# Attention scores over 64 rows on two halves of the array, with keys and queries turned before they are split

## The diff under test

The scores are no longer one product over 128 rows (the high and the low part stacked). The two halves of the array each hold 64 rows, the head dimension: the lower half meets the keys of one tile, the upper half those of the next, 512 columns each into two banks, and the ninth key tile goes alone, 128 columns, on one half. Three products are made (high by high, low query by high key, high query by low key) where four were before. Keys and queries are turned raw, as float32, one block of each per slot, 64 rows at a time on two halves; ScalarE then copies the high part from PSUM and VectorE subtracts for the low part. GpSimd no longer splits them; it adds the query pairs, written twice, and takes over the addition of the output halves from VectorE. The probabilities are turned by 64 queries on each half of the array, in rounds of five and four key tiles, where there were three rounds of three. The lag from scores to turning is three tiles with four buffers, where it was two with three. In the diff the functions that are replaced are left out; they stand in the kernel above.

```diff
-    LAG = 2
+    KSPLIT = 5
+    LAG = 3
+    PB = 4
...
-            ident_r = sb("ident_r", [P, P], f32r)
-            q_sum = sb("q_sum", [P, QT, D])
-            k_split = sb("k_split", [P, 2, KT, 2, D], f32r)
-            q_split = sb("q_split", [P, QT, 3, D], f32r)
+            q_sum = sb("q_sum", [P, QT, 2, D])
-            k_t = sb("k_t", [P, 2, S], f32r)
-            q_t = sb("q_t", [P, 2, QT + 1, P], f32r)
-            probs = sb("probs", [P, 3, S])
-            neg_max = sb("neg_max", [P, 3])
-            exp_sum = sb("exp_sum", [P, 3])
-            exp_inv = sb("exp_inv", [P, 3])
+            kq = [sb("kq_hi", [P, KT, 3, P], f32r), sb("kq_lo", [P, KT, 3, P], f32r)]
+            q_mix = [sb("q_mix_hi", [P, 3, HALF], f32r), sb("q_mix_lo", [P, 3, HALF], f32r)]
+            probs = sb("probs", [P, PB, S])
+            neg_max = sb("neg_max", [P, PB])
+            exp_sum = sb("exp_sum", [P, PB])
+            exp_inv = sb("exp_inv", [P, PB])
-            score_ps = ps("score_ps", [P, 3, BANK])
-            ring_ps = ps("ring_ps", [P, RB, BANK])
+            score_ps = ps("score_ps", [P, 3 * BANK])
+            ring_ps = ps("ring_ps", [P, 4, BANK])
...
-            PREP_AT = {0: (0, 1, "k0 k1"), 1: (0, 1, "k2 q0"), 2: (0, 1, "q1 q2"),
-                       5: (1, 0, "k0 k1"), 6: (1, 0, "k2 q0"), 7: (1, 0, "q1 q2")}
-            PV_AT = {5: (0, 0, 0, 0, 3), 6: (0, 0, 0, 3, 6), 7: (0, 0, 0, 6, KT),
-                     8: (0, 0, 1, 0, 5), 0: (1, 0, 1, 5, KT), 1: (1, 1, 0, 0, 5), 2: (1, 1, 0, 5, KT),
-                     3: (1, 1, 1, 0, 5), 4: (1, 1, 1, 5, KT)}
+            PV_AT = {6: (0, 0, 0, 0, 5), 7: (0, 0, 0, 5, KT), 8: (0, 0, 1, 0, 5), 0: (1, 0, 1, 5, KT),
+                     1: (1, 1, 0, 0, 5), 2: (1, 1, 0, 5, KT), 3: (1, 1, 1, 0, 5), 5: (1, 1, 1, 5, KT)}
...
+            def block_parts(p, c, i):
+                query = exists(query_block(p, i)[0])
+                parts = ["k"] if exists(p + 1) else []
+                if query:
+                    parts = ["q"] + parts if (c + 1) % 2 else parts + ["q"]
+                return parts
+            def block_number(p, i):
+                return QT * (p + 1) + i
+            def block_ring(p, i):
+                return i % 2 if isinstance(p, int) and p < 0 else 1
+            KEYS_OF = ((0, KSPLIT), (KSPLIT, KT))
+            BLOCK_AT = (KT - KSPLIT) * HALF
+            def turned_probs(r):
+                begin, end = KEYS_OF[r]
+                return ring_ps[:, 2 * r:2 * r + 2, 0:(end - begin) * HALF]\
+                    .rearrange("p b (c q) -> p b c q", q=HALF)
...
+                def sum_q(p, part):
...
+                    q_of = [q_raw[:, tiles, f, :].unsqueeze(2).to_broadcast([P, count, 2, D]) for f in range(2)]
+                    nc.gpsimd.tensor_tensor(q_sum[:, tiles, :, :], *q_of, ALU.add).then_inc(q_sum_made, 1)
...
+                def add_parts(p, hd, half, normalised):
...
+                    nc.gpsimd.tensor_tensor(x_flat[own, bass.ds(p * SQ + half * NV, NV)],
+                                            o_parts[own, 0, :], o_parts[own, 1, :], ALU.add)\
...
+                LOWER, UPPER = slice(0, HALF), slice(HALF, P)
...
+                PRODUCTS = ((0, 0), (1, 0), (0, 1))
+                def scores(p, c, i):
+                    pe.wait_ge(kq_made, block_number(p, i) - Q_LEAD + 1)
                     at_least(pe, scores_drained, p * QT + i)
+                    settle()
+                    k_at = 2 * (c % 2)
+                    q_at = [m[:, i - Q_LEAD + (QT if i < Q_LEAD else 0), 1, :] for m in kq]
+                    q_mixed = [[m[:, hd:hd + 2, :].rearrange("p u q -> p (u q)") for m in q_mix] for hd in range(2)]
+                    parts = [(0, q_mixed[0]), (1, q_mixed[1])] if i == MIX else [(0 if i < MIX else 1, q_at)]
+                    steps = [(hd, q_of, *w) for hd, q_of in parts for w in PRODUCTS]
+                    steps = [(n, *step) for n, step in enumerate(steps)]
+                    end = len(steps) - 1
+                    def eight(n, hd, q_of, wq, wk):
+                        for rows, at in ((LOWER, 0), (UPPER, BANK)):
+                            last = nc.tensor.matmul(score_ps[:, at:at + BANK], q_of[wq][rows, :],
+                                                    kq[wk][rows, HEAD_BLOCKS[hd], k_at, :],
+                                                    start=(n == 0), stop=(n == end))
+                        return last
+                    def ninth(n, hd, q_of, wq, wk):
+                        rows = LOWER if hd == 0 else UPPER
+                        return nc.tensor.matmul(score_ps[:, 2 * BANK:2 * BANK + P], q_of[wq][rows, :],
+                                                kq[wk][rows, GROUP, k_at, :], start=(n == 0), stop=(n == end))
+                    if i != MIX:
+                        for step in steps:
+                            eight(*step)
+                            last = ninth(*step)
+                    else:
+                        half = len(PRODUCTS)
+                        for step in steps[:half]:
+                            last = ninth(*step)
+                        last.then_inc(mix_begun, 1)
+                        for step in steps:
+                            eight(*step)
+                        pe.wait_ge(mix_begun, p + 1)
+                        settle()
+                        for step in steps[half:]:
+                            last = ninth(*step)
                     last.then_inc(scores_made, 1)
...
+                def turn_rows(ring, at, of):
+                    for half, rows in enumerate((LOWER, UPPER)):
+                        last = nc.tensor.transpose(ring_ps[:, 2 * ring + half, at:at + HALF], of(rows),
+                                                   ident[rows, rows])
+                    return last
+                def turn_probs(pair, tile, r, buf):
+                    begin, end = KEYS_OF[r]
+                    for kt in range(begin, end):
+                        last = turn_rows(r, (kt - begin) * HALF, lambda rows: probs[rows, buf, kt * P:(kt + 1) * P])
+                    last.then_inc(probs_turned, 1)
+                def turn_block(p, c, i):
+                    ring = block_ring(p, i)
+                    k_tiles = k_raw[:, :, :, :].rearrange("p h t d -> p (h t d)")
+                    tile = query_block(p, i)[1]
+                    for n, part in enumerate(block_parts(p, c, i)):
+                        of = k_tiles[:, i * P:(i + 1) * P] if part == "k" else \
+                            q_sum[:, tile, :, :].rearrange("p u d -> p (u d)")
+                        last = turn_rows(ring, BLOCK_AT + n * HALF, lambda rows: of[rows, :])
+                    last.then_inc(kq_turned, 1)
...
+                def turns(p, c, i):
+                    pair, tile = turned_tile(p, i)
+                    number = pair * QT + tile
+                    buf = (c + i - LAG) % PB
+                    if exists(pair):
+                        pe.wait_ge(probs_made, number + 1)
+                        at_least(pe, probs_lo_made, 2 * number - 1)
+                        settle()
+                        turn_probs(pair, tile, 0, buf)
+                    if has_block(p, i):
+                        block_inputs(p, i)
+                        at_least(pe, kq_made, block_number(p, i) - (1 if isinstance(p, int) and p < 0 else 0))
+                        if exists(pair):
+                            at_least(pe, probs_lo_made, 2 * number)
+                        settle()
+                        turn_block(p, c, i)
+                        if exists(pair):
+                            turn_probs(pair, tile, 1, buf)
...
                             last = nc.tensor.matmul(o_ps[:, 0:NV],
-                                                    v_split[:, hd, kt, :, :].rearrange("p a d -> p (a d)"),
+                                                    v_split[:, hd, KEY_TILES[hd][kt], :, :].rearrange("p a d -> p (a d)"),
...
+                def slot(p, c, i):
+                    if exists(p):
+                        scores(p, c, i)
+                    turns(p, c, i)
...
+                    act.wait_ge(probs_turned, 2 * (pair * QT + tile) + r + 1)
+                    nc.scalar.activation(probs_place(probs_hi, tile, r), turned_probs(r), ACT.Copy)\
+                        .then_inc(probs_hi_made, 1)
+                def block_high(p, c, i):
+                    act.wait_ge(kq_turned, block_number(p, i) + 1)
+                    at_least(act, scores_made, p * QT + max(0, i - (QT - Q_LEAD - 1)))
+                    for of, (hi, _) in block_moves(p, c, i):
+                        last = nc.scalar.activation(hi, of, ACT.Copy)
+                    last.then_inc(kq_hi_made, 1)
...
+                def probs_low(pair, tile, r, after_block):
+                    if after_block is not None:
+                        dve.wait_ge(kq_hi_made, after_block + 1)
+                    nc.vector.tensor_tensor(probs_place(probs_lo, tile, r), turned_probs(r),
```

(181 more changed lines are left out.)

207 lines of the change are left out of this document (56 added, 151 removed).

## The computation

```python
def _attn_ref(q, k, v):                       # q, k, v: (4, 8, 1152, 64), float32
    q_pool = q.reshape(B, H, S // 2, 2, D).mean(axis=3)      # 576 queries per head
    scores = (1 / sqrt(D)) * q_pool @ k.transpose(0, 1, 3, 2)
    scores = scores - scores.max(-1, keepdims=True)
    attn = exp(scores)
    attn = attn / (attn.sum(-1, keepdims=True) + 1e-09)
    return attn @ v
def reference(...):
    x = attn_out.transpose(0, 2, 1, 3).reshape(2304, 512)
    h = x @ w_in          # 512 -> 2048
    x = (h * cos(h)) @ w_out
    h = x @ w2_in
    return where(h > 0, h, exp(min(h, 0)) - 1) @ w2_out
```

## Baseline

| | us |
|---|---|
| time, median of 3 (lowest to highest) | 1401.39 (1399.35 to 1402.38) |
| span of the profiled execution | 1397.9 |
| TensorE busy, whole span | 1345.6 (96%) |
| VectorE busy | 964.2 (69%) |
| ScalarE busy | 806.3 (58%) |
| GpSimd busy | 583.7 (42%) |
| TensorE busy from 30 to 590 us (attention) | 537.77 of 560 |
| TensorE busy from 690 us to the end (dense layers) | 695.61 of 708 |

### One profiled run, no edit

The page is one execution under the profiler, slowest core; times in us unless marked ns, Lnnn a source line. Parts: engine busy times, 40 slices in busy tenths (PEclk is TensorE's granted clock), DMA queues, the critical chain, the costliest instruction groups (busy, mean ns, idle before and its releaser), DMA issues.

```text
span 1397.9 us, 26075 instructions
## 1 busy us (share of the span) xinstructions
PE 1345.6 (96%) x8336; PEld 1275.7 (91%) x8336; DVE 964.2 (69%) x2004; ACT 806.3 (58%) x1665; POOL 583.7 (42%) x594
## 2 busy tenths in 40 slices
PE   6999999999999998799999999999999999999998
PEld 5999999999999997789999999998899999999997
DVE  5888888888888886798676777789534343433433
ACT  6989999899998896555343444455423232222322
POOL 5777777777777763672111111157311111111110
PEclk9999999999999999999999999999999999999999
DMA  3111111112111110330000000033000000000000
GB/s 119 52 51 51 51 51 53 57 51 58 52 51 51 51 47 1 106 98 23 1 0 0 0 0 0 0 91 109 28 1 23 1 23 0 23 0 23 0 23 23
DMA packets 52329, 50.34 MB, mean 36 GB/s; under 512 B 2880, under 2 KB 37696, under 8 KB 52288
## 3 DMA queue, kind: packets, MB, share of 16 engines
q1 hardware_dynamic: 52288, 49.82, 12.6%
HBM read 45.09 MB, written 4.72 MB: 36 GB/s over the span
## 4 chain that ended last, share of the span: by engine, by line
PE 49%; DVE 8%; POOL 1%; issue 1%; ACT 0%; POOLq 0%; DVEq 0%
PE y_ps L843 25%; PE h_ps L820 25%; DVE act_out L1011 3%; DVE act_out L1018 2%; POOL arg L793 1%; DVE act_out L1004 1%; DVE arg L993 1%; DVE act_out L1026 1%; ACT w_in_hi L955 0%; DVE x_lo L986 0%; POOL w_out_lo L778 0%; ACT L914 0%; DVE g_lo L1036 0%; POOL w_in_lo L778 0%; DVE stage L886 0%
## 5 line engine op out<-in xcount | busy, mean ns | idle before, releaser
L820 PE MATMUL h_ps<-x_hi,w_in_hi 128*128 128x384 f32 x768 | 259.1, 337 | 5.0 <-DVE x_lo L986 5.0
L820 PE MATMUL h_ps<-x_hi,w_in_lo 128*128 128x384 f32 x768 | 258.9, 337 | 0.0
L820 PE MATMUL h_ps<-x_lo,w_in_hi 128*128 128x384 f32 x768 | 258.4, 337 | 0.0
L367 POOL TENSOR_SCALAR probs<-probs,exp_inv 128x1152 f32<-128x1152 f32 x144 | 178.1, 1237 | 159.9 <-DVE exp_inv L561 159.9
L928 ACT ACTIVATE g_hi<-act_out 128x384 fp32r<-128x384 f32 x192 | 100.8, 525 | 245.4 <-DVE act_out L1026 204.8
L569 DVE TENSOR_SCALAR_CACHE_REDUCE probs<-score_ps 128x1152 f32<-128x1152 f32 x144 | 195.5, 1358 | 61.0 <-PE score_ps L398 57.8
L578 DVE TENSOR_TENSOR probs_lo<-ring_ps,probs_hi 128x384 fp32r<-128x384 f32 x432 | 223.3, 549 | 13.5 <-ACT probs_hi L479 10.7
L998 DVE TENSOR_SCALAR arg<-h_ps 128x384 f32<-128x384 f32 x96 | 53.5, 558 | 235.8 <-PE h_ps L820 235.8
L479 ACT ACTIVATE probs_hi<-ring_ps 128x384 fp32r<-128x384 f32 x432 | 192.2, 501 | 34.6 <-PE ring_ps L412 31.9
L412 PE MATMUL ring_ps<-ident,probs 128*128 128x128 f32 x1296 | 189.0, 280 | 13.5 <-POOL probs L367 10.1
L398 PE MATMUL score_ps<-k_t,q_t 128*128 128x384 f32 x960 | 193.2, 339 | 2.6 <-DVE probs L569 1.9
(11 more groups left out here) (69 smaller groups left out, 2747.1 us busy)
## 6 DMA issues: line engine op xcount, KB each, us to landing
k_raw<-in_k_dram SPq DMA_DIRECT2D x32, 288.0 KB, 2.8
q_raw<-in_q_dram SPq DMA_DIRECT2D x16, 576.0 KB, 4.4
v_raw<-in_v_dram SPq DMA_DIRECT2D x32, 288.0 KB, 2.8
stage<-in_moe_w_in_dram SPq DMA_DIRECT2D x32, 256.0 KB, 3.0
stage<-in_moe_w_out_dram SPq DMA_DIRECT2D x32, 256.0 KB, 2.6
out_dram<-stage SPq DMA_DIRECT2D x12, 192.0 KB, 2.1
out_dram<-stage SPq DMA_DIRECT2D x12, 128.0 KB, 2.3
out_dram<-stage SPq DMA_DIRECT2D x12, 64.0 KB, 1.8
```

Of the source, the lines that this page charges most:

```text
L367: nc.gpsimd.tensor_scalar(probs[:, r, :], probs[:, r, :], exp_inv[:, r:r + 1], 1.0, ALU.mult, ALU.mult).then_inc(probs_made, 1)
L820: last = nc.tensor.matmul(h_ps[:, j % HR, 0:TB], w_in[w][:, c, j * P:(j + 1) * P], x_split[x][:, c, :], start=(i == 0), stop=(i == len(ste ...
```

## On the chip

New time over old: 0.9777, so faster.

The changed kernel takes 1370.15 us (median of 4, 1369.18 to 1371.21) against 1400.92 us before: ratio 0.9777, 95% interval 0.9763 to 0.9791, 31 us less. Its profiled execution spans 1367.8 us.

A forecast was written before the change was run, and what follows sets the result against it. TensorE bounds the attention, then VectorE: 3.44 instead of 3.72 us per tile gives 40 us back over 144 tiles, less 2 or 3 for start and end, dense layers unchanged. Predicted 1363 us, 1338 to 1392; faster 0.86.

The forecast's parts named there:

- TensorE bounds the attention before: Attention of the kernel before: TensorE busy 439 of 450 us, 3.63 of 3.72 us per tile; VectorE 3.24, ScalarE 3.32.
- The halves overlap, in scores and turns: TensorE, per tile: scores fall from 1.13 to 0.84 us (0.93 with mixed tile), turns of probabilities from 0.95 to 0.5.
- the other way (no overlap, 1440 us): Array halves do not overlap: scores 1.6 us, turns 0.95, TensorE 4.0 us per tile, about 1440 us; chance of slower 0.10.
- The forecast of 0.28 us per product: Score product on TensorE: 512 columns on both halves at once, then 128 on one, about 640 columns or 0.28 us.
- TensorE's 2.75 us per tile: TensorE's need per tile after the change, about 2.75 us, a little more for changes of array mode; before, 3.63.
- Then VectorE is the limit, near 3.3 us per tile: After the change VectorE limits the attention, near 3.3 us per tile, with ScalarE near 3.1.
- 3.44 us per tile in all: Attention time per query tile after the change, taken as 3.44 us where it was 3.72.
- The terms given for VectorE: Per tile: probabilities' low halves 1.5 instead of 1.65 us, output additions of 0.32 lost, key and query low halves 0.42 gained.
- The longer lag makes the waits for normalised probabilities mostly go: Attention pipeline: with a lag of three tiles and four buffers, these waits should mostly go; no separate size given.
- 40 us given back: Attention: 144 tiles at 3.44 instead of 3.72 us give 40 us back.
- 2 or 3 us lost at start and end: A longer start and end of the attention pipeline costs 2 or 3 us.

## Afterwards

### Why the prediction was right

The main cause: TensorE's work per tile shrank because two matmuls over 64 rows run side by side on the two halves of the array, and VectorE, next in line, had been relieved enough to let the tile follow. Neither is enough alone. With both matmuls of each score product on the same half (half of the scores are then copies) the changed kernel took 1448.4 us, with both turns of each pair on the same half 1432.5 us, both slower than the 1401 us before. With the additions of the output halves put back on VectorE it took 1410.9 us, a little slower than before as well (ratio 1.0065, 1.0038 to 1.0091). The additions moved to GpSimd in the kernel before, where TensorE was busy 98% of the time, brought 4 us of the 31. The longer lag and GpSimd's relief from splitting keys and queries were not tried alone in the kernel before. TensorE's idle time bounds them there: 11 of the 450 us from 100 to 550 us, about 13 us over the 144 tiles (an estimate from these two numbers), so the 31 us needed less busy time of TensorE.

The steps one by one:

- TensorE bounds the attention before: right. VectorE's relief of 2.8 us per pair of heads bought 0.3 us there.
- The halves overlap, in scores and turns: right, and the other way (no overlap, 1440 us) falls; it was priced too low, since the scores alone on one half gave 1448 us. A score product (two matmuls of 512 columns and one of 128) takes 0.35 us; on one half the two alone take 0.47. The forecast of 0.28 us per product was too low: it counted the columns of the busier half at the rate of the old matmuls. A pair of 64-query turns takes 0.06 us, 0.13 on one half. TensorE's 2.75 us per tile was therefore too small. Where it waits for nothing, a tile takes it 3.13 us with eight products with the values (scores start at 338.19 and 341.32 us), 3.38 with ten (352.27 and 355.65), and the mixed tile 2.7 (345.03 to 347.70); four, four and one of them make 28.7 us per pair, 3.2 per tile. That is as much as VectorE needs, so this error of 0.45 us did no harm.
- Then VectorE is the limit, near 3.3 us per tile, with 3.44 us per tile in all: right for the tile (3.43 us measured), a little high for VectorE (28.5 us per pair, 3.16 per tile). The terms given for VectorE (3.24 less 0.15 and 0.32, plus 0.42) add up to 3.19 and not 3.3, and nothing was worked out for the step from there to 3.44. That the tile came out within 0.01 us is luck. That VectorE really holds the tile is shown by the 2.8 us of additions put back: 2.6 us longer per pair, VectorE 98% busy. That it doesn't do so alone is shown by the two kernels with one half, where added time on TensorE makes a pair 4.7 and 3.7 us longer, and by the mixed tile: VectorE waits 1.2 us for its double scores, and then TensorE 0.96 us until they are drained, as there is one score buffer.
- The longer lag makes the waits for normalised probabilities mostly go: right, and far too weak. With the lag of two tiles in the changed kernel the time was 1535.6 us, because inverse, normalisation, turn, high part and both low halves then close a ring of 4.52 us once per tile. VectorE now computes the inverse after the second low half; the old order had it after the first of three, and the old kernel ran at 3.73 us with a lag of two.
- 40 us given back, 2 or 3 us lost at start and end: the first is right (14 middle pairs at 2.7 us are 38 us, were they undisturbed), the loss is bigger. The first pair costs 3.9 us more, and the two returns of the four-pair loop cost 8 us, which the prediction did not have at all. That is why 1370 and not 1363 us came out.

The first pair. TensorE begins slowly in both kernels. In the changed one:

```profile
34.70 0.30 PE L441 MATMUL score_ps<-kq_hi 64*128 64x128 f32 x1
35.34 0.30 PE L441 MATMUL score_ps<-kq_hi,kq_lo 64*128 64x128 f32 x1
...
39.35 0.22 PE L441 MATMUL score_ps<-kq_hi 64*128 64x128 f32 x1
39.69 0.22 PE L441 MATMUL score_ps<-kq_hi,kq_lo 64*128 64x128 f32 x1
```

Until about 37.5 us a score product takes 0.64 us, from then on 0.35. In the kernel before six score matmuls take 2.26 us at first and 1.31 from 15.4 us on:

```profile
11.71 2.26 PE L398 MATMUL score_ps<-k_t,q_t 128*128 128x384 f32 x6 [0.69 <-ACT q_t L499]
...
15.43 1.31 PE L398 MATMUL score_ps<-k_t,q_t 128*128 128x384 f32 x6 [0.74 <-DVE probs L569]
```

With the loop written out the first pair's code is the same, and TensorE was fast from 30.3 us on: 32.6 us for the pair instead of 34.3. Seven us less of the slow stretch brought 1.7 us, so the 22 us between 15.4 and 37.5 are enough for the 3.9 (an estimate). With the additions moved in the kernel before TensorE was fast from 24.5 us on, and the first pair took 33.4 us instead of 30.4. What ends the slow stretch stays open; no run here sets it.

The two returns, in the changed kernel's timeline:

```profile
172.23 0.21 PEld L433 LDWEIGHTS score_ps<-kq_hi 64*128 64x128 f32 x2 [3.27 <-issue]
...
299.40 0.22 PEld L433 LDWEIGHTS score_ps<-kq_hi 64*128 64x128 f32 x2 [3.67 <-issue]
```

"issue" means that the profile shows nothing that was waited for. The label alone proves little, since the wait for the drain behind the mixed tile stands under it too; but here VectorE and ScalarE wait for TensorE meanwhile (3.5 and 3.7 us at the first return, 4.0 and 4.4 at the second). By count a pair has 361 matmuls and as many weight loads, so the body of four pairs holds some 2,890 instructions of TensorE, that of two pairs 1,440, and the old body of one pair 500. The old kernel's pairs show no such step, the kernel with two pairs in its body and a lag of two tiles shows none at its six returns (its TensorE waits over 1 us in each tile, which could hide a short one), and with the same lag and four pairs it is 3.5 and 4.3 us. That fits a wait for instructions, and the DMA queues agree. The changed kernel from 60 to 160 us, and in the second idle stretch, 295.9 to 299.5 us:

```profile
q8 instruction: 9, 0.15, 0.7%
q14 instruction: 7, 0.06, 0.2%
...
q8 instruction: 1, 0.02, 2.3%
q14 instruction: 3, 0.02, 1.7%
```

Instructions are loaded all the way, 16 packets in 100 us, and four in the 3.6 us of the return. In the kernel before (100 to 500 us) and in the one with two pairs in its body (130 to 550 us) these two queues move nothing: the loop's code is loaded once. So the change made the loop's code too long to stay, and that is the price of its returns. The Trainium skill, page Runtime: NRT & Kernel Launch, section Instruction fetch mechanics, says that TensorE holds 2,048 instructions and that a taken branch whose target is no longer held forces a fetch; the sizes above lie on the two sides of that figure, and no run here places the limit closer. With the loop written out the long waits went and shorter ones, 1.4 us with a slow clock behind them, came elsewhere, and the time stayed at 1369.3 us. So writing out a loop is no cure here; a body short enough might be, but the only one tried had the shorter lag as well.

The Trainium skill, page TensorE: Matmul & The Clock Gate, section Part 3: Packing small matmuls, says that matmuls in different row groups run at the same time. The runs with one half agree: 0.47 against 0.35 us per score product, 0.13 against 0.06 us per pair of turns.

### What to carry to other kernels

Operands of 64 rows are worth placing on both halves of the array, for products and for turns, but price a pair of 512-column matmuls by a measured pair and not by columns. When the busiest engine's work is cut, list the next engine's work per tile, since here its relief decided whether anything came of it; and walk the ring of dependencies from one tile to the next: its length divided by the lag is a floor of its own. A body repeated so that buffer numbers come out constant can grow too long to be held, and then has a price at each return of the loop (3.4 and 4.7 us here). Compare the matmuls of the first pair with later ones before the start is called pipeline filling.

### What was unexpected of the hardware

A short idle stretch of TensorE can be followed by a slower clock. Windows of the changed kernel around its second return (granted clock in the third column from the end):

```profile
296.00:300.00 4.00, 0.57 (x6) 0.59 (x7) 0.89 (x4) 0.94 (x2) 2.72 (x2) 1.00 0.23 76
300.00:302.00 2.00, 2.00 (x29) 1.78 (x26) 1.11 (x1) 0.69 (x2) 0.00 (x0) 0.60 0.01 4
302.00:304.00 2.00, 2.00 (x10) 1.80 (x10) 2.00 (x7) 2.00 (x5) 0.07 (x1) 0.54 0.00 0
304.00:306.00 2.00, 2.00 (x33) 1.80 (x33) 0.67 (x2) 1.31 (x4) 1.96 (x2) 1.00 0.04 8
```

TensorE was idle 3.5 us and soon after was granted 0.60 and 0.54 of the full clock on average in two windows of 2 us, which is 3.4 us at the lower level of 1.2 GHz; the tile behind the return took 4.2 us where it takes 3.4. After the first return, 3.1 us idle, the clock stayed at 2.4 GHz. So the length of the idle stretch alone doesn't tell whether the clock falls. In the kernel with the loop written out 1.4 us of idle time was followed by 0.82, 0.50 and 0.82 in the next three stretches of 2 us.

The granted clock doesn't tell of the slow start. It reads 1.00 there, and yet a 128-column matmul takes 0.30 us, the time it takes at the granted level of 1.2 GHz behind the return (300.43 us), and 0.22 us elsewhere:

```profile
20.00:30.00 10.00, 8.38 (x75) 7.65 (x73) 6.22 (x13) 5.03 (x9) 4.12 (x4) 1.00 0.01 2
30.00:38.00 8.00, 7.30 (x68) 6.62 (x67) 7.06 (x17) 6.09 (x13) 4.34 (x4) 1.00 0.48 145
```

The two halves don't keep the program's order between them. In the tile from 341.3 us on, the half without a ninth key tile starts its first turn at 342.14 us, while the last score matmul on the other half, which stands ahead of it in the program, starts at 342.35:

```profile
342.14 0.28 PE L465 MATMUL ring_ps<-ident,probs 64*128 64x64 f32 x2
342.35 0.22 PE L441 MATMUL score_ps<-kq_lo,kq_hi 64*128 64x128 f32 x1
```

Changing from 128 rows to 64 has a gap: the last matmul with the values starts at 341.10 us and the first score at 341.32, 0.22 us on, where those matmuls otherwise start 0.13 us apart; in the kernel before, the same step took 0.13.
